# Strassen's scheme for the up-projection of a fused attention, feed-forward and gated-convolution kernel

### What does this kernel compute?

```python
scores = scale * np.matmul(q_c, k_c.transpose(0, 1, 2, 4, 3))      # per 64-row chunk and head
attn = softmax(scores)                                               # with 1e-9 added to the sum
x = np.matmul(attn, v_c)                                             # -> (B, S, D), 8 x 576 x 512
xn = (x - mu) / np.sqrt(var + 1e-06) * g_ln
x = x + np.maximum(xn @ w_ch1, 0.0) @ w_ch2                          # 512 -> 2048 -> 512
h = np.maximum(x @ w_in, 0.0)                                        # 512 -> 1024
c = depthwise_conv3(h, conv_w)                                       # along the sequence, zero padded
out = (h * sigmoid(c)) @ w_out                                       # 1024 -> 512
```

### What was edited?

Chunks 2 to 8 do the up-projection in "quads": two tiles of the hidden dimension (q and q + 8), both halves of the inner dimension (k 0 and 1, k 2 and 3), both halves of the columns. A quad is a 2 by 2 block product, done by the Winograd form of Strassen's scheme in seven block products of six matmuls of 256 columns (42) where two plain tiles have 24 of 512. DVE makes four combinations of the blocks of xn once a chunk, now scaled by 1/std and the gain before the product. POOL makes four combinations of weight blocks for each of eight quads, once, during chunk 1, and splits them; SP writes all seven to DRAM and reads 1.8 MB back for each quad into one of three slots, which lie where the plain weights were. The PSUM sums are taken between the products by copies (ACT) and adds (DVE). The down-projection, attention and the convolution stage keep their matmuls; the last two `down` tiles of chunk 1 move into the first quad, ACT's split of w_out into the first convolution batch, and the multiplication of the output by 1/std is gone for the chunks with quads.

```diff
--- before.py
+++ after.py
...
+RSTD_AT = 1
+SUM_AT, MEAN_AT, SQSUM_AT, VAR_AT, SCALE_AT, BLOCK_AT = 9, 10, 11, 12, 13, 14
+QUADS = 8
+BLOCK_QUADS = {1: 0, 2: 1, 3: 2, 4: 3}
+MEAN_QUAD, VAR_QUAD = 5, 6
+SEVEN = 7
...
+    wq_dram = nc.dram_tensor("wq_scratch", (P, QUADS, 2, SEVEN, 2 * P), F32, kind="Internal").ap()
...
+    STAGES, STAGE_TILES = 2, 6
...
+    FIRST_QUADS = 2
...
+    CHUNKS_BY_QUADS = NC - FIRST_QUADS
+    ALL_QUADS = QUADS * CHUNKS_BY_QUADS
...
             for gl_ in range(1, GP):
...
+                load_group(1, gl_)
+            load_group(2, 0)
+            load_group(2, 1)
+            sp.wait_ge(wl_done, W_IN)
+            for s_at, f_at, k_at in ((0, 0, 0), (1, 0, 1), (2, QUADS, 1)):
+                tiles, cols = slice(f_at, f_at + QUADS), slice(k_at * 2 * P, (k_at + 1) * 2 * P)
+                sp.dma_start(wq_dram[:, :, 0, s_at, :], w1h[:, tiles, cols].bitcast(F32)).then_inc(plain_out, 16)
+                sp.dma_start(wq_dram[:, :, 1, s_at, :], w1l[:, tiles, cols].bitcast(F32)).then_inc(plain_out, 16)
+
+            def load_stage(q):
+                i, use = q % STAGES, q // STAGES
+                if use:
+                    sp.wait_ge(combos_made[i], use)
+                sp.dma_start(stage_raw[i][:, 0, :], w1[:, q, :]).then_inc(stage_in[i], 16)
+                sp.dma_start(stage_raw[i][:, 1, :], w1[:, q + QUADS, :]).then_inc(stage_in[i], 16)
+
+            def store_combos(q):
+                i, use = q % STAGES, q // STAGES
+                sp.wait_ge(combos_made[i], use + 1)
+                sp.dma_start(wq_dram[:, q, 0, SEVEN - 4:SEVEN, :], s_hi[i][:, :, :].bitcast(F32)).then_inc(combos_out[i], 16)
+                sp.dma_start(wq_dram[:, q, 1, SEVEN - 4:SEVEN, :], s_lo[i][:, :, :].bitcast(F32)).then_inc(combos_out[i], 16)
+
+            def load_quad(n):
+                if n >= WSLOTS:
+                    sp.wait_ge(p3_done, n - WSLOTS + 1)
+                sp.dma_start(wq[n % WSLOTS][:, :, :, :].bitcast(F32), wq_dram[:, n % QUADS, :, :, :]).then_inc(quad_in[n % WSLOTS], 16)
+
+            load_group(2, 2)
+            load_group(2, 3)
+            sp.wait_ge(plain_out, 6 * 16)
+            sp.wait_ge(ffn1_done, hidden_before(1) + STAGE_TILES)
+            load_stage(0)
+            load_stage(1)
+            load_group(3, 0)
+            store_combos(0)
+            load_stage(2)
+            load_group(3, 1)
+            for q in range(1, QUADS):
+                store_combos(q)
+                if q + 2 < QUADS:
+                    load_stage(q + 2)
+            for i in range(STAGES):
+                sp.wait_ge(combos_out[i], 32 * (QUADS // STAGES))
+            sp.wait_ge(ffn1_done, hidden_before(1) + 2 * SEVEN)
+            load_quad(0)
+            load_quad(1)
+            sp.wait_ge(ffn1_done, hidden_before(2))
+            load_quad(2)
+            for n in range(WSLOTS, ALL_QUADS):
+                c, q = FIRST_QUADS + (n - WSLOTS) // QUADS, (n - WSLOTS) % QUADS
+                if c + 1 < NC and q - 1 in BLOCK_QUADS:
+                    after_next = (c + 1) * GP + BLOCK_QUADS[q - 1] + SLOTS
+                    if after_next < NG:
+                        load_group(after_next // GP, after_next % GP)
+                load_quad(n)
...
+            for q in range(QUADS):
+                i, use = q % STAGES, q // STAGES
+                pool.wait_ge(stage_in[i], 32 * (use + 1))
+                if use:
+                    pool.wait_ge(combos_out[i], 32 * use)
+                first, second = stage_raw[i][:, 0, :], stage_raw[i][:, 1, :]
+                a11, a12, a21, a22 = first[:, 0:2 * P], first[:, 2 * P:], second[:, 0:2 * P], second[:, 2 * P:]
+                sums = s_raw[i]
+                nc.gpsimd.tensor_tensor(sums[:, 0, :], a21, a22, ALU.add).then_inc(s_one, 1)
+                nc.gpsimd.tensor_tensor(sums[:, 2, :], a11, a21, ALU.subtract).then_inc(s_all, 1)
+                pool.wait_ge(s_one, q + 1)
+                nc.gpsimd.tensor_tensor(sums[:, 1, :], sums[:, 0, :], a11, ALU.subtract).then_inc(s_two, 1)
+                pool.wait_ge(s_two, q + 1)
+                nc.gpsimd.tensor_tensor(sums[:, 3, :], a12, sums[:, 1, :], ALU.subtract).then_inc(s_all, 1)
+                pool.wait_ge(s_all, 2 * q + 2)
+                nc.gpsimd.tensor_copy(s_hi[i][:, :, :], sums[:, :, :]).then_inc(s_cast, 1)
+                pool.wait_ge(s_cast, q + 1)
+                nc.gpsimd.tensor_tensor(s_lo[i][:, :, :], sums[:, :, :], s_hi[i][:, :, :].bitcast(F32),
+                                        ALU.subtract).then_inc(combos_made[i], 1)
...
+
+            A11, A12, A22, S1, S2, S3, S4 = range(SEVEN)
+
+            def product(n, o, a, b, start, done):
+                w = wq[n % WSLOTS]
+                pe.wait_ge(block_lo, SEVEN * (n // QUADS) + b + 1)
+                for k in range(2):
+                    wh, wl = w[:, 0, a, k * P:(k + 1) * P], w[:, 1, a, k * P:(k + 1) * P]
+                    xh, xl = hi_block(b)[:, k, :], lo_block(b)[:, k, :]
+                    nc.tensor.matmul(o, wh, xh, start=start and k == 0, stop=False, skip_group_check=True)
+                    nc.tensor.matmul(o, wh, xl, start=False, stop=False, skip_group_check=True)
+                    mm = nc.tensor.matmul(o, wl, xh, start=False, stop=k == 1, skip_group_check=True)
+                if done is not None:
+                    mm.then_inc(done, 1)
+
+            def down_half(n, low, ds):
+                m, q = divmod(n, QUADS)
+                j, f, slot = m + FIRST_QUADS, q + QUADS * low, slot_of(n, low)
+                pe.wait_ge(quad_lo, 4 * n + (3 if low else 4))
+                for d in ds:
+                    if q == 0 and not low:
+                        pe.wait_ge(x2_done, (j - 1) * KC + d + 1)
+                    mm = split_product(ps_out(d), w2h[:, f, d * P:(d + 1) * P], w2l[:, f, d * P:(d + 1) * P],
+                                       hidden(slot, True), hidden(slot, False), q == 0 and not low, q == QUADS - 1 and bool(low))
+                    if q == QUADS - 1 and low:
+                        mm.then_inc(ffn2_done, 1)
+
+            def down_last(f, ds):
+                pe.wait_ge(hl_done, hidden_before(1) + f + 1)
+                for d in ds:
+                    mm = split_product(ps_out(d), w2h[:, f, d * P:(d + 1) * P], w2l[:, f, d * P:(d + 1) * P],
+                                       hh[:, f % RING, :], hl[:, f % RING, :], False, f == FT - 1)
+                    if f == FT - 1:
+                        mm.then_inc(ffn2_done, 1)
+
+            def downs(n, part_):
+                if n == 0:
+                    f, ds = ((FT - 2, (0, 1)), (FT - 2, (2, 3)), (FT - 1, (0, 1)), (FT - 1, (2, 3)))[part_]
+                    down_last(f, ds)
+                else:
+                    at_, low, ds = ((n - 2, 1, (2, 3)), (n - 1, 0, (0, 1)), (n - 1, 0, (2, 3)), (n - 1, 1, (0, 1)))[part_]
+                    if at_ >= 0:
+                        down_half(at_, low, ds)
+
+            def quad(c, q, attend, score_next):
+                n = (c - FIRST_QUADS) * QUADS + q
+                pe.wait_ge(quad_in[n % WSLOTS], 16 * (n // WSLOTS + 1))
+                if n == 0:
+                    pe.wait_ge(hl_done, hidden_before(FIRST_QUADS))
+                else:
+                    pe.wait_ge(quad_lo, 4 * n - 1)
+                product(n, ps_run, A11, 0, True, p1_done)
+                downs(n, 0)
+                pe.wait_ge(snap_one_done, n + 1)
+                product(n, ps_run, S2, 1, False, p6_done)
+                downs(n, 1)
+                if attend and q in BLOCK_QUADS:
+                    turn(c + 1, BLOCK_QUADS[q])
+                if attend and q == MEAN_QUAD:
+                    feature_mean(c + 1, 1, mean_done, score_next)
+                if attend and q == VAR_QUAD:
+                    feature_mean(c + 1, 2, var_done, score_next)
+                pe.wait_ge(snap_u_done, n + 1)
+                product(n, ps_run, S3, 2, False, p7_done)
+                if n:
+                    pe.wait_ge(last_added, n)
+                product(n, ps_five, S1, 3, True, None)
+                product(n, ps_two, A12, 4, False, p2_done)
+                pe.wait_ge(snap_v_done, n + 1)
+                product(n, ps_run, A22, 5, False, p4_done)
+                if attend and q in BLOCK_QUADS:
+                    if BLOCK_QUADS[q] == 0:
+                        pe.wait_ge(std_done, c)
+                    if score_next or BLOCK_QUADS[q] + 1 < GP:
+                        values_and_scores(c + 1, BLOCK_QUADS[q])
+                    else:
+                        values(c + 1, BLOCK_QUADS[q])
+                downs(n, 2)
+                pe.wait_ge(two_added, 2 * n + 2)
+                product(n, ps_five, S4, 6, False, p3_done)
+                downs(n, 3)
...
-            with pe.Fori(1, NC - 2) as j:
-                chunk(j, True, True)
-            chunk(NC - 2, True)
-            chunk(NC - 1, False)
+            chunk(1, True, True)
```

(261 more changed lines are left out.)

63 lines of the change are left out of this document (32 added, 31 removed).

### What did one profiled run look like?

How to read it: one execution, slowest core, us unless ns; L and a number is a source line. 1 busy time by engine, 2 the same in 40 slices (tenths; PEclk the granted TensorE clock), 3 DMA queues, 4 the chain that set the end, 5 groups by cost and what they waited for, 6 DMA issues and landing times.

```text
span 1286.5 us, 21239 instructions
## 1 busy us (share of the span) xinstructions
PE 1274.6 (99%) x8754; PEld 1102.6 (86%) x8754; DVE 676.7 (53%) x1028; ACT 389.4 (30%) x637; POOL 69.4 (5%) x73
## 2 busy tenths in 40 slices
PE   7999999999999999999999999999999999999999
PEld 7999888888888888888888888889998999999987
DVE  6666644544545544544544534116865666756661
ACT  4733213213313213212222222115633333323330
POOL 3900000000000000000000000411000000000000
PEclk9999999999999999999999999999999999999999
DMA  9120210210210210110110100211120110101001
GB/s 352 59 75 26 83 50 1 82 49 0 82 49 0 82 49 11 70 49 28 54 49 33 50 1 33 103 66 70 38 70 17 62 63 22 61 29 49 33 17 58
DMA packets 29117, 69.88 MB, mean 54 GB/s; under 512 B 2448, under 2 KB 2448, under 8 KB 28560
## 3 DMA queue, kind: packets, MB, share of 16 engines
q1 hardware_dynamic: 24320, 59.79, 13.2%
q10 hardware_dynamic: 4752, 9.44, 1.9%
HBM read 50.35 MB, written 18.87 MB: 54 GB/s over the span
## 4 chain that ended last, share of the span: by engine, by line
PE 99%; DVE 0%; DMA 0%; ACT 0%; issue 0%; SPq 0%; ACTq 0%
PE ps L431 31%; PE ps L433 31%; PE ps L432 31%; PE ps L479 3%; PE ps L469 1%; PE ps L445 1%; PE ps L512 0%; PE ps L511 0%; DMA k_sb<-in_kk 0%; PE ps L518 0%; PE ps L524 0%; ACT probT L683 0%; DVE row_max L891 0%; DVE prob L913 0%; DVE prob L894 0%
## 5 line engine op out<-in xcount | busy, mean ns | idle before, releaser
L972 DVE SCALAR_TENSOR_TENSOR hl<-ps,hh 128x512 fp32r<-128x512 f32 (+1 forms) x160 | 101.4, 634 | 323.2 <-ACT hh L707 323.0
L431 PE MATMUL ps<-xnh,w1h 128*128 128x512 f32 (+1 forms) x640 | 239.4, 374 | 0.0
L431 PE MATMUL ps<-hh,w2h 128*128 128x512 f32 (+1 forms) x640 | 238.8, 373 | 0.0
L433 PE MATMUL ps<-hh,w2l 128*128 128x512 f32 (+1 forms) x640 | 235.8, 369 | 0.0
L433 PE MATMUL ps<-xnh,w1l 128*128 128x512 f32 (+1 forms) x640 | 235.8, 368 | 0.0
L432 PE MATMUL ps<-xnl,w1h 128*128 128x512 f32 (+1 forms) x640 | 235.6, 368 | 0.0
L432 PE MATMUL ps<-hl,w2h 128*128 128x512 f32 (+1 forms) x640 | 235.5, 368 | 0.0
L707 ACT ACTIVATE hh<-ps 128x512 fp32r<-128x512 f32 (+1 forms) x160 | 88.1, 550 | 427.3 <-PE ps L433 427.3
L431 PEld LDWEIGHTS ps<-xnh,w1h 128*128 128x128 f32 x640 | 120.6, 188 | 21.6
L433 PEld LDWEIGHTS ps<-hh,w2l 128*128 128x128 f32 x640 | 120.6, 188 | 20.6
L433 PEld LDWEIGHTS ps<-xnh,w1l 128*128 128x128 f32 x640 | 120.6, 189 | 20.2
(11 more groups left out here) (94 smaller groups left out, 1824.1 us busy)
## 6 DMA issues: line engine op xcount, KB each, us to landing
qv_sb<-in_qv SPq DMA_DIRECT2D x34, 512.0 KB, 3.5
x_scratch<-x_cur ACTq DMA_DIRECT2D x9, 1024.0 KB, 4.3
y_raw<-x_scratch SPq DMA_DIRECT2D x8, 1152.0 KB, 5.7
out<-o_sb SPq DMA_DIRECT2D x36, 256.0 KB, 2.0
k_sb<-in_kk SPq DMA_DIRECT2D x34, 256.0 KB, 3.6
w_raw<-in_w SPq DMA_DIRECT2D x8, 1024.0 KB, 12.0
wi_raw<-in_w_in SPq DMA_DIRECT2D x1, 2048.0 KB, 7.7
wo_raw<-in_w_out SPq DMA_DIRECT2D x1, 2048.0 KB, 8.4
```

What stands on the lines that cost most here:

```text
L431: nc.tensor.matmul(o, wh, xh, start=first, stop=False)
L433: return nc.tensor.matmul(o, wl, xh, start=False, stop=last)
L972: nc.vector.scalar_tensor_tensor(hl[:, f % RING, cols], ps_hid(f)[:, cols], 0.0, hh[:, f % RING, cols].bitcast(F32), ALU.max, ALU.subtract ...
```

### How long did it take before?

| | |
|---|---|
| median of 3 runs | 1287.83 us (1287.24 to 1288.28) |
| the profiled execution: own time, span | 1288.26 us, 1286.5 us |
| PE, PEld busy | 1274.6 us (99%), 1102.6 us (86%) |
| DVE, ACT, POOL busy | 676.7 us (53%), 389.4 us (30%), 69.4 us (5%) |
| granted TensorE clock | 1.00 in every slice |
| copies of x_next to x_cur (one a chunk) of chunks 1 and 2 start at | 137.55 us, 232.75 us |
| ReLU of tile 0 of chunk 1 starts at | 131.15 us |
| a load of 2048 KB (w_in), issue to landing | 7.7 us |
| attention's load of 512 KB, issue to landing | 3.5 us |

### Did it help?

The edit cost 1.5% of the run time.

The kernel takes 1307.66 us (median of 4 runs, 1306.89 to 1308.45) against 1287.87 us before (1287.24 to 1288.28): 1.0154 times as long, 95% interval 1.0137 to 1.0172, or 19.8 us slower. The profiled execution took 1307.29 us, with a span of 1305.5 us against 1286.5 us, 19.0 us more.

A forecast was written before the change was run, and what follows sets the result against it. TensorE, busy 99% of the span, was taken to bound the kernel: 1288 - 23 (products) + 17 (start) + 16 (waits inside quads) = 1298 us, 8 times in 10 between 1274 and 1318; slower 0.64.

The forecast's parts named there:

- the waits inside the quads: TensorE waits for DVE's sums around the layer norm: 3 us a chunk, 18 us for six, entered as 16 us.
- The saving of the products: Up-projection on TensorE: 5.04 us a quad against 5.45 us, 0.41 us saved, about 23 us for 56 quads.
- The start: First quad ready at about 235 us, TensorE there at about 218: 17 us of idle TensorE expected.
- the first combination: POOL's combinations wait for six tiles of chunk 1, about 157 us into the span.
- a held-up load: One load of attention in SP's queue holds the third and fourth quad back by some 4 us.
- the store and the load behind them: After POOL's last combinations, a store and the first quad's load: an estimated 13 us.
- a late DVE: In-order DVE has a 3.3 us reciprocal in quad 6, some ten operations of about 0.7 us in quad 7.
- the three quads around the layer norm: Waits of 0.9, 0.8 and 1.2 us estimated in these quads, 3 us a chunk.
- The case for a faster kernel: Down-projections cover the waits in quads, only the start costs, POOL is quicker: near 1275 us; chance of faster 0.3.

### Why was the prediction right, and what it lacked?

The forecast was 1298 us, slower; the kernel went from 1287.9 to 1307.7 us (ratio 1.0154, interval 1.0137 to 1.0172). The main cause is the hand-over to the quads: TensorE waits 17.7 us for the weight combinations and then runs 5.3 us at half its clock. In the table below that costs 18.4 and 2.5 us, 20.9 together, more than the 20.1 us that the chunks with quads save. With the combinations of two quads in place of eight, those of the other six left out, the kernel took 1285.95 us. On top come two smaller losses, of which one was not forecast. That the sum came within 10 us is in part luck: the waits inside the quads were put 8.6 us too high, and 8.3 us lost in the convolution stage were not in it.

The spans differ by 19.0 us, and the sum from the two timelines is:

| | us |
|---|---|
| start of the first quad: 236.4 us against 218.0 us (chunk 2 before at 223.4, less the 5.4 us of matmuls that moved into the quad) | +18.4 |
| the first quad at the lower clock, 13.05 us against 10.56 | +2.5 |
| quads 6 and 7 of six chunks, 0.27 + 0.97 us each | +7.4 |
| convolution stage, 413.1 us against 404.8 | +8.3 |
| six chunks, 92.26 us each where nothing waits, against 95.20; the last 84.5 against 87.0 | -20.1 |
| left over, most of it irregular waits ahead of attention's matmuls | +2.5 |

- The saving of the products, forecast as 23 us (42 matmuls at 0.12 us against 24 at 0.227 us), is 17.9 us. A quad with its down-projection takes 10.56 us in place of 10.88 for two plain tiles, 0.32 us less and not 0.41, 56 times. (The other 2.2 us of the table's 20.1 come with attention's matmuls, which add 1.72 us to a quad where they added 1.81 us to two tiles.) The matmuls of 256 columns are as quick as forecast; those of 512 columns between them start about 0.231 us apart in place of 0.227. Why was not tested.
- The start, forecast as a wait of 17 us, was 17.7 us. The mechanism was right and POOL's work well sized (7.1 us for a quad against 7.2), but that the size of the wait came so close is luck. The forecast's own terms, 157 us for the first combination, 58 for eight, 4 for a held-up load and 13 for the store and the load behind them, add up to 232 us and not to the 235 that it used. Measured were 161.3, 56.7, 7.8 and 10.6 us, 236.4 in all. A load of attention that waits in SP's queue ahead of the stores held POOL up; with it put behind the first quad's weights the kernel took 1300.6 us. The forecast named the wait and not what follows it: 2.5 us at the lower clock.
- The waits inside the quads, forecast as 16 us by way of a late DVE, were 7.4 us. The mechanism was right for quad 7, the largest part: with DVE's reciprocal cut to 8 columns, the others left out, quad 7 went from 11.53 to 10.56 us, and the kernel took 1299.9 us. The size failed. The forecast had 0.9, 0.8 and 1.2 us in the three quads around the layer norm; quad 5 lost nothing, quad 6 0.27 us and quad 7 0.97 us. Why quad 6 loses its 0.27 us was not tested.
- The step that failed is one that was left out. ACT's split of w_out moved into the first convolution batch, and with it POOL's subtractions, one behind each cast; the forecast gave the move no price. There DVE was nearly full already (37.6 of 42 us from 882 to 924 us of the kernel before). Operations of 0.75 to 0.81 us that fell on a subtraction took up to 1.85 us, TensorE lost 6.1 us in five waits (by the distances of its starts) and 1.7 us by the lower clock behind them, and the stage 8.3 us. With POOL writing zeros in place of subtracting the kernel took 1300.5 us, and no DVE operation was stretched; with the casts moved from ACT to POOL, and the subtractions left, 1306.1 us. The Trainium skill, in "SBUF — State Buffer", section "Who interferes with whom", says that a VectorE instruction with two SBUF inputs contends with a GpSimd instruction that reads SBUF and not with one that only writes; the traces agree (0.97 us in the mean of DVE's taps beside the subtractions, 0.81 us beside the writing of zeros). The same pattern, argued from the overlap and not tested, lengthened the start: beside DVE's layer norm of chunk 2, POOL's operations of 0.74 us took up to 1.19 us, and DVE's four scalings 4.64 us in place of 2.73.

The case for a faster kernel, near 1275 us, was that the waits inside the quads are covered and POOL is quick. Neither held: the waits were half covered, and POOL took the time that was forecast. It needed the start to go as well: with the three losses taken away together, by leaving out the work behind each, the kernel takes 1274.2 us, 0.9895 times the kernel before (interval 0.9879 to 0.9912). So the scheme's saving is real, and 1% is what there was to win before anything was paid for it.

### What carries over to other kernels?

Where one engine is busy 99% of the time, a scheme that saves it arithmetic is priced by its hand-overs: list what the first use needs, follow it through every engine and queue, and compare with the time at which the busy engine arrives. Price each piece of work that a change moves, also the one that only makes room: see which engine is full where it lands, and whose operations get longer there. A saving of 0.3 us times 56 is lost to one wait of 18 us.

### What did the runs show of the hardware?

TensorE's clock fell to half (1.2 of 2.4 GHz) during the 17.7 us without work (0.58 granted in their mean), and during the 13.5 us too (0.69), and came back after 5.3 us of matmuls each time. It also fell at 938.0 us in the convolution stage, where the longest wait was 2.25 us, behind four of 0.3 to 1.2 us within the 20 us before; the first tile's matmuls from TensorE's timeline of the kernel after:

```profile
937.34 0.50 PE L573 MATMUL ps<-woh,gh 128*128 128x512 f32 x1 [2.25 <-DVE gl L1509]
...
938.64 0.63 PE L574 MATMUL ps<-wol,gh 128*128 128x512 f32 x1
939.07 0.63 PE L575 MATMUL ps<-woh,gl 128*128 128x512 f32 x1
...
941.78 0.39 PE L573 MATMUL ps<-woh,gh 128*128 128x512 f32 x1
```

They start 0.43 us apart until 941.2 us, twice the usual distance: these short waits cost 1.7 us more than their sum.

A matmul of 256 columns whose weights are new each time starts every 0.12 us although the record of one weight load is 0.19 us long: as recorded the loads overlap one another, so PEld's busy share (87%) doesn't say how near it is to a limit.
